# Both heads' scores in the two halves of the array, no moves of q and k, and an earlier gate

## The chip, the cores and the metric

The kernel runs on one core of one Trainium2 chip. The metric is the device time of one execution in microseconds. The time before is the median of three runs, 846.63 us (846.32 to 847.01). A profile of one more execution shows every instruction of the engines (TensorE, VectorE, ScalarE, GpSimd, and SyncE, which issues the transfers) and every transfer.

## The reference

Inputs: q, k and v of 4 batches x 8 heads x 576 tokens x 64 features, all float32. It computes

```python
q, k = rotate(q), rotate(k)                  # rotary embedding by position
scores = q @ k.T / 8                         # for each batch and head, 576 x 576
attn = softmax(scores)                       # with the row's maximum subtracted
x = attn @ v                                 # heads side by side: 4 x 576 x 512
xn = (x - mean(x)) / sqrt(var(x) + 1e-6) * g_ln
x = x + relu(xn @ w_ch1) @ w_ch2             # 512 -> 2048 -> 512
gate = sigmoid(causal_conv5(x, conv_w))      # per channel, zero before the first token
out = (gate * (x @ w_val)) @ w_out
```

## The kernel before

There are two stages, in an order of instructions written out by hand for each engine; semaphores tie the engines together.

**Attention.** Two heads make a pair, and there are 16 pairs. Features lie on the partitions: head 0 of the pair on 0 to 63, head 1 on 64 to 127. For each pair SyncE loads q and k (`load_qk`); GpSimd rotates them (`prepare`: two products with cosine and sine, a sum) and splits the result into a high part, which the fast type fp32r holds, and the remainder as a low part. In `stack`, SyncE then issues nine SBUF-to-SBUF moves that put a head's high part of q on partitions 0 to 63 and its low part on 64 to 127, and each part of k on both halves. With that, four products of 128 rows give a head's scores: every one multiplies high and low q at once with one part of k. The tile `parts` has a single buffer, so the next pair's parts wait until the moves have landed. The first two pairs (`NATIVE`) do plain float32 products of 64 rows on unsplit q and k instead.

A pair has five steps t, each of 128 query rows (the last has 64). For each step and head: the score products into two PSUM banks of that head (`ps_scores`, single buffered); VectorE takes the row maximum (`maxima`); ScalarE takes the exponential and its row sum (`exps`); TensorE transposes the result (`turn`), ScalarE copies head 0's transposes to SBUF and VectorE head 1's and those of the last 64 keys (TAILS); then TensorE multiplies with v (`values`), one head per half of the output partitions, and turns the outputs into token rows (`tokens`). `PE_ORDER`, `ACT_ORDER` and `DVE_ORDER` (from line 44 on) say in which order each engine takes these; work of the pair before is named "last ...". The scores of head 0 of a step wait for head 0's exp of the step before, since they overwrite its banks, and those of head 1 for head 1's:

```python
at_least(pe, probs_ready, UNITS * pair + 2 * t + h - 1)
```

In pairs 14 and 15 VectorE also takes statistics and scales token rows for the first chunk, and in pairs 3 to 11 ScalarE and VectorE split slabs of the weights.

**Chunks.** The 2304 tokens are done in chunks of 512, 512, 512, 512 and 256. In a chunk, step f of 16 does `up` (12 products into `ps_h[f % 2]`) and then the `down` of the step before (12 products, accumulated in four banks `ps_y`). The list `CHUNK` puts in between the gate of the chunk before (`GATE`: split, conv on VectorE, sigmoid, value, gated, project) and the start of the next chunk (statistics, scaling, turn and eviction of its token tiles 0 to 3). Value, project and the turns share two banks, `ps_ring`. `x_tok` holds two token tiles, so tiles 2 and 3 can be loaded only when 0 and 1 have been turned.

Of the kernel before, what the change touches and what calls it, by code (L numbers as in the profile page):

```python
# [13 lines left out]
P = 128  # L14
# [8 lines left out]
NC = S // 2  # L23
# [120 lines left out]
def dve_steps(pair):  # L144
# [13 lines left out]
    if pair == PAIRS:  # L158
# [4 lines left out]
        2: [("conv", 0)], 3: [("sigmoid", 0)], 4: [("conv", 1)], 5: [("sigmoid", 1)],  # L163
        6: [("conv", 2), ("value", 0)], 7: [("sigmoid", 2), ("gated", 0), ("value", 1)],
        8: [("conv", 3), ("gated", 1), ("value", 2)], 9: [("sigmoid", 3), ("gated", 2), ("value", 3)],
        10: [("gated", 3), ("gated parts", 0), ("gated parts", 1)], 11: [("gated parts", 2), ("gated parts", 3)],
        12: [("project", 0), ("project", 1)], 13: [("project", 2), ("project", 3)]}
CHUNK = []
for f in range(FT):
    if f == 15:  # L170
        CHUNK += [("next stats", 2), ("next stats", 3), ("next scale", 2), ("next scale", 3)]
    CHUNK.append(("up", f))
    if f < 2:
        CHUNK += [("residual", 2 * f), ("residual", 2 * f + 1)]
# [12 lines left out]
    CHUNK += [("last " + kind, n) for kind, n in GATE.get(f, [])]  # L187
# [33 lines left out]
def program(nc, qk, v, cos, sin, ident, g_ln, w_ch1, w_ch2, w_val, conv_w, w_out, out):  # L221
# [3 lines left out]
    with ExitStack() as ctx:  # L225
# [28 lines left out]
        with ExitStack() as early:  # L254
# [11 lines left out]
            parts = tile("parts", [P, 4, S], F32R)  # L266
            stacked_qk = [[tile(f"qk{n}{h}", [P, 3, S], F32R) for h in range(2)] for n in range(2)]
# [77 lines left out]
        stacked = [sem(f"stacked{n}") for n in range(2)]  # L345
# [64 lines left out]
        V_LOADS = 3 * 16  # L410
        LOADS = 5 * 16
        STACKS = 9 * 16

        def stacks(pair):

            return STACKS * (pair // 2)

        def prepared_by(pair):

            return 0 if pair < 1 else 3 + 6 * (pair - 1)  # L420
# [48 lines left out]
        def turn_bank(c, t):  # L469
            return ps_ring[t % 2] if c else head_bank[t]  # L470
# [21 lines left out]
        def _(sp):  # L492
# [11 lines left out]
            def load_v(pair):  # L504
                par = pair % 2
                at_least(sp, out_ready, 2 * (pair - 1))
                if pair == 0:
                    sp.wait_ge(cleared_tails, 4)
                sp.dma_start(v_main[par][:, :, :].rearrange("p (t h) d -> p t (h d)", h=2),
                             v[pair * S:pair * S + FULL * P, :].rearrange("(t p) n -> p t n", p=P)).then_inc(v_loaded[par], 16)  # L510
                for h in range(2):
                    sp.dma_start(v_tail[par][h][h * D:(h + 1) * D, :],
                                 v[pair * S + FULL * P:(pair + 1) * S, h * D:(h + 1) * D]).then_inc(v_loaded[par], 16)

            def stack(pair):
                par = pair % 2
                at_least(sp, scores_ready, UNITS * (pair - 1) if pair >= NATIVE + 2 else 0)
                sp.wait_ge(prepared, prepared_by(pair))
                main, tail = slice(0, FULL * P), slice(FULL * P, S)
                for h in range(2):  # L520
                    src = parts[h * D:(h + 1) * D, :, :].bitcast(F32)
                    for n in range(2):
                        dst = stacked_qk[par][h][n * D:(n + 1) * D, :, :].bitcast(F32)
                        if h == 0 and n == 0:
                            moves = [(dst, src[:, 0:3, :])]
                        else:
                            moves = [(dst[:, 0, :], src[:, 3 * n, :])]
                            if h == 0:
                                moves += [(dst[:, 1:3, :], src[:, 1:3, :])]
                            else:  # L530

                                moves += [(dst[:, 1:3, TAIL:S], src[:, 1:3, main]), (dst[:, 1:3, 0:TAIL], src[:, 1:3, tail])]
                        for to, part in moves:
                            sp.dma_start(to, part).then_inc(stacked[par], 16)  # L534

            def double(pair):
# [3 lines left out]
                else:  # L540
                    sp.wait_ge(prepared, prepared_by(pair))
                q, k = own[pair][:, 0, :], own[pair][:, 1, :]
                low, high = slice(0, D), slice(D, P)
                moves = [((high, 0, S), q[low, :]), ((high, S, S + NC), k[low, NC:]), ((low, 0, S), q[high, :]),
                         ((low, S, S + TAIL), k[high, FULL * P:]), ((low, S + TAIL, S + NC), k[high, 0:NC - TAIL])]
                for (to, begin, end), part in moves:
                    sp.dma_start(other[pair][to, begin:end], part).then_inc(doubled[pair], 16)
# [68 lines left out]
            for pair in range(PAIRS):  # L616
# [4 lines left out]
                if NATIVE <= pair + 1 < PAIRS:  # L621
                    stack(pair + 1)
# [60 lines left out]
        def _(pool):  # L683
# [7 lines left out]
            def prepare(pair):  # L691
# [11 lines left out]
                at_least(pool, stacked[1 - par], stacks(pair - 1))  # L703
                pool.tensor_tensor(parts[:, 0:2, :], by_cos[:, :, :], zeros[:, :, :], ALU.add).then_inc(prepared, 1)  # L704
                pool.wait_ge(prepared, before + 4)
                for n in range(2):
                    pool.tensor_tensor(parts[:, 3 - n, :], by_cos[:, n, :], parts[:, n, :].bitcast(F32),  # L707
                                       ALU.subtract).then_inc(prepared, 1)
# [54 lines left out]
        def _(pe):  # L763
            def scores(pair, h, t):
                start, rows = QT[t]
                par = pair % 2
                if t == 0 and h == 0:
                    if pair >= NATIVE:
                        pe.wait_ge(stacked[par], stacks(pair))
                    elif pair == 0:  # L770
                        pe.wait_ge(first_prepared, 6)
                at_least(pe, probs_ready, UNITS * pair + 2 * t + h - 1)
                if pair == 0 and t == 1 and h == 0:
                    pe.wait_ge(first_prepared, 9)
                if pair < NATIVE and t == DOUBLED_FROM[pair] and h == 0:
                    pe.wait_ge(doubled[pair], 5 * 16)
                if pair < NATIVE and t >= DOUBLED_FROM[pair]:

                    for c in range(2):
                        at = h if c == h else 1 - h  # L780
                        half = slice(at * D, (at + 1) * D)
                        if c == h:
                            q = own[pair][half, 0, start:start + rows]
                            k = own[pair][half, 1, 0:NC] if h == 0 else own[pair][half, 1, NC - TAIL:FULL * P]
                        else:
                            q, k = other[pair][half, start:start + rows], other[pair][half, S:]
                        last_one = pe.matmul(ps_scores[h][0:rows, c, 0:NC], q, k, start=True, stop=True)
                    last_one.then_inc(scores_ready, 1)
                    return
                if pair == 0:  # L790

                    q, k = (own[0][h * D:(h + 1) * D, n, :] for n in range(2))
                    spans = [(0, 0, 0, NC), (1, 0, NC, S)] if h == 0 else \
                            [(0, 0, FULL * P, S), (0, TAIL, 0, NC - TAIL), (1, 0, NC - TAIL, FULL * P)]
                    for c, at, begin, end in spans:
# [581 lines left out]
```

## Time and profile before

| | |
|---|---|
| median of 3 runs | 846.63 us |
| profiled execution | 852.31 us, of which the span from first to last instruction is 850.2 |
| TensorE busy | 814.0 us (96%) |
| VectorE, ScalarE, GpSimd busy | 417.9, 307.3, 220.4 us |
| granted TensorE clock, mean | 0.984 |
| transfers | 102.63 MB, 121 GB/s |

Busy TensorE says little: the ends of its pipelined products are modelled, so short waits between products are counted as busy. Lengths of stages are read from the starts of named instructions instead, and the reason of a wait from the instruction that ended last before it.

### The profile page before, as it was taken

The page shows a single profiled execution, that of the slowest core. Times are in us where ns is not written, and L with a number is a line of the kernel's source. Part 1 is how long each engine was busy: PE and PEld are TensorE (multiplying, and loading weights), DVE is VectorE, ACT ScalarE, POOL GpSimd, SP SyncE. Part 2 cuts the span into 40 slices and gives each one's busy share as a digit, 9 for nine tenths or more (in the row PEclk, how much of TensorE's full clock was granted, in tenths as well). Part 3 has the DMA queues.
Part 4 walks back from the last instruction along what each step waited for, and adds up shares of the span by engine and source line. Part 5 has one row for each costly group of instructions (what it writes and reads, how often), then busy time and mean ns, then how long its engine had stood idle before and what let it go on. Part 6 is the DMA issues. An engine that isn't in the chain of part 4 may idle for free.

```text
span 850.2 us, 12235 instructions
## 1 busy us (share of the span) xinstructions
PE 814.0 (96%) x4648; PEld 650.9 (77%) x4648; DVE 417.9 (49%) x767; ACT 307.3 (36%) x668; POOL 220.4 (26%) x144
## 2 busy tenths in 40 slices
PE   7999999999997989999999998999998999999996
PEld 4567667677775768888888886888887888889996
DVE  4667677778764774413454203463213643027406
ACT  2667566677564652211420212210213112132222
POOL 4767777678776000000000000000000000000002
PEclk8999999999998999999999999999999999999999
DMA  6699899989888434332400216000251002030350
GB/s 180 135 212 222 211 243 220 227 223 229 208 202 208 113 89 138 99 125 81 118 0 1 99 38 209 1 1 9 103 187 49 0 1 99 35 139 1 128 219 26
DMA packets 71369, 102.63 MB, mean 121 GB/s; under 512 B 12816, under 2 KB 49808, under 8 KB 68496
## 3 DMA queue, kind: packets, MB, share of 16 engines
q1 hardware_dynamic: 70880, 101.26, 43.5%
q8 instruction: 38, 0.62, 0.3%
q10 hardware_dynamic: 432, 0.59, 0.2%
q14 instruction: 19, 0.16, 0.1%
HBM read 62.53 MB, written 13.63 MB: 90 GB/s over the span
## 4 chain that ended last, share of the span: by engine, by line
PE 66%; SPq 10%; DMA 9%; POOL 9%; DVE 4%; issue 2%; ACT 1%; POOLq 0%; ACTq 0%; DVEq 0%
SPq L534 8%; PE ps_h L914 8%; PE ps_h L912 8%; PE ps_h L913 8%; PE ps_y L914 7%; PE ps_y L913 7%; PE ps_y L912 7%; DMA qk<-parts 5%; PE ps_ring L912 3%; PE ps_ring L913 3%; PE ps_ring L914 3%; PE ps_out L843 3%; POOL parts L707 3%; POOL parts L704 3%; DMA swapped<-in_qk 2%
## 5 line engine op out<-in xcount | busy, mean ns | idle before, releaser
L1258 DVE SCALAR_TENSOR_TENSOR h_lo<-ps_h,h_hi 128x512 fp32r<-128x512 f32 (+1 forms) x80 | 51.0, 638 | 302.8 <-ACT h_hi L1070 302.8
L1070 ACT ACTIVATE h_hi<-ps_h 128x512 fp32r<-128x512 f32 (+1 forms) x80 | 44.5, 556 | 318.7 <-PE ps_h L914 318.4
L1019 ACT ACTIVATE probs<-ps_scores,neg_max 128x576 f32<-128x576 f32 (+1 forms) x160 | 118.2, 740 | 83.2 <-DVE neg_max L1174 82.6
L1174 DVE TENSOR_REDUCE neg_max<-ps_scores 128x1 f32<-128x576 f32 (+1 forms) x160 | 117.4, 749 | 56.7 <-PE ps_scores L804 45.9
L912 PE MATMUL ps_h<-normed_hi,w_hi 128*128 128x512 f32 (+1 forms) x320 | 119.7, 374 | 0.0
L912 PE MATMUL ps_y<-h_hi,w_hi 128*128 128x512 f32 (+1 forms) x320 | 119.6, 374 | 0.0
L913 PE MATMUL ps_h<-normed_lo,w_hi 128*128 128x512 f32 (+1 forms) x320 | 119.2, 373 | 0.0
L914 PE MATMUL ps_h<-normed_hi,w_lo 128*128 128x512 f32 (+1 forms) x320 | 119.2, 373 | 0.0
L914 PE MATMUL ps_y<-h_hi,w_lo 128*128 128x512 f32 (+1 forms) x320 | 118.8, 371 | 0.0
L913 PE MATMUL ps_y<-h_lo,w_hi 128*128 128x512 f32 (+1 forms) x320 | 118.8, 371 | 0.0
L717 POOL TENSOR_TENSOR rstd<-moments,eps 128x1 f32<-128x1 f32 x18 | 4.3, 240 | 381.2 <-DVE moments L1222 380.0
L803 PE MATMUL ps_scores<-qk 128*128 128x288 f32 x280 | 87.1, 330 | 13.7 <-DMA qk<-parts 13.2
L824 PE MATMUL ps_turn<-ident,probs 128*128 128x128 f32 (+1 forms) x640 | 89.6, 268 | 0.8 <-DVE pt L1183 0.7
L824 PEld LDWEIGHTS ps_turn<-ident,probs 128*128 128x128 f32 (+1 forms) x640 | 70.1, 142 | 12.6 <-ACT probs L1019 6.6
L843 PE MATMUL ps_out<-pt,v_main 128*64 128x288 f32 x512 | 78.3, 429 | 0.9 <-DVE pt L1181 0.9
L804 PE MATMUL ps_scores<-qk 128*128 128x288 f32 x280 | 78.5, 299 | 0.0
L914 PEld LDWEIGHTS ps_h<-normed_hi,w_lo 128*128 128x128 f32 x320 | 60.2, 188 | 11.6
L912 PEld LDWEIGHTS ps_y<-h_hi,w_hi 128*128 128x128 f32 x320 | 60.8, 190 | 10.7
L913 PEld LDWEIGHTS ps_y<-h_lo,w_hi 128*128 128x128 f32 x320 | 60.8, 190 | 10.6
L913 PEld LDWEIGHTS ps_h<-normed_lo,w_hi 128*128 128x128 f32 x320 | 60.3, 188 | 11.3
L912 PEld LDWEIGHTS ps_h<-normed_hi,w_hi 128*128 128x128 f32 x320 | 60.3, 188 | 11.1
L914 PEld LDWEIGHTS ps_y<-h_hi,w_lo 128*128 128x128 f32 x320 | 60.7, 190 | 10.4
(139 smaller groups left out, 1259.1 us busy)
## 6 DMA issues: line engine op xcount, KB each, us to landing
raw<-in_qk SPq DMA_DIRECT2D x15, 576.0 KB, 5.7
swapped<-in_qk SPq DMA_DIRECT2D x60, 144.0 KB, 6.1
qk<-parts SPq DMA_DIRECT2D x28, 256.0 KB, 4.6
spare<-in_w_ch SPq DMA_DIRECT2D x13, 512.0 KB, 4.5
qk<-parts SPq DMA_DIRECT2D x14, 432.0 KB, 4.6
qk<-parts SPq DMA_DIRECT2D x42, 144.0 KB, 4.7
v_main<-in_v SPq DMA_DIRECT2D x16, 256.0 KB, 3.2
x_scratch<-tokens SPq DMA_DIRECT2D x16, 256.0 KB, 3.2
```

The lines of the kernel that those rows point to most:

```text
L534: sp.dma_start(to, part).then_inc(stacked[par], 16)
L803: pe.matmul(ps_scores[h][0:rows, c, 0:NC], lhs, stacked_qk[par][h][:, 1, cols], start=True, stop=False)
L804: last_one = pe.matmul(ps_scores[h][0:rows, c, 0:NC], lhs, stacked_qk[par][h][:, 2, cols], start=False, stop=True)
L824: last_one = pe.transpose(ps_turn[g][:, n * P:n * P + rows], p[0:rows, key:key + P], id_sb[0:rows, 0:rows])
L843: last_one = pe.matmul(ps_out[h * D:(h + 1) * D, 0:NC], lhs, pt[:, block_, cols], start=(n == 0), stop=(n == FULL))
L912: pe.matmul(out_, w_hi, hi, start=opens, stop=False)
L913: pe.matmul(out_, w_hi, lo, start=False, stop=False)
L914: return pe.matmul(out_, w_lo, hi, start=False, stop=closes)
L1019: act.activation(p[0:rows, h, :].rearrange("p (c n) -> p c n", c=2), ps_scores[h][0:rows, :, 0:NC], ACT.Exp, bias=neg_max[0:rows, par, t, ...
L1070: act.activation(h_hi[:, f % 2, 0:CHS[c]], ps_h[f % 2][:, 0:CHS[c]], ACT.Relu).then_inc(h_hi_ready, 1)
L1174: dve.tensor_reduce(neg_max[0:rows, pair % 2, t, h:h + 1], ps_scores[h][0:rows, :, 0:NC], AX.XY, ALU.max, negate=True).then_inc(max_ready, 1)
L1258: dve.scalar_tensor_tensor(out=h_lo[:, f % 2, 0:CHS[c]], in0=ps_h[f % 2][:, 0:CHS[c]], scalar=0.0, in1=h_hi[:, f % 2, 0:CHS[c]].bitcast(F3 ...
```

## The change

q and k are no longer moved. The parts of a pair stay where GpSimd writes them, in a tile with two buffers: high parts of q and k, then low parts, head 0 on partitions 0 to 63 and head 1 on 64 to 127. A step's scores are twelve products of 64 rows: for each half of the keys, high x high, high x low and low x high, each for head 0 in the upper half of the array and then head 1 in the lower half. Low x low is left out. Both heads' products stand at head 0's place in the order (head 1's place issues nothing), and wait for both heads' exps of the step before. GpSimd subtracts in one instruction instead of two. The keys of head 1 are no longer taken in another order, so v is loaded in four transfers per pair instead of three, and the first two pairs copy their halves in two moves instead of five.

In the chunks, the gate's steps from the convolution on lie closer: it ends with step 11 instead of 13. Statistics and scaling of tiles 0 and 1 stand at steps 8 and 9 instead of 4 and 5, their turn at 12 instead of 14, statistics of tiles 2 and 3 after `up` of 14. Tile 2 is turned in a bank of `ps_h`, tile 3 in the first ring bank.

```diff
-        2: [("conv", 0)], 3: [("sigmoid", 0)], 4: [("conv", 1)], 5: [("sigmoid", 1)],
-        6: [("conv", 2), ("value", 0)], 7: [("sigmoid", 2), ("gated", 0), ("value", 1)],
-        8: [("conv", 3), ("gated", 1), ("value", 2)], 9: [("sigmoid", 3), ("gated", 2), ("value", 3)],
-        10: [("gated", 3), ("gated parts", 0), ("gated parts", 1)], 11: [("gated parts", 2), ("gated parts", 3)],
-        12: [("project", 0), ("project", 1)], 13: [("project", 2), ("project", 3)]}
+        2: [("conv", 0)], 3: [("sigmoid", 0), ("conv", 1)], 4: [("sigmoid", 1), ("conv", 2), ("value", 0)],
+        5: [("sigmoid", 2), ("gated", 0), ("conv", 3), ("value", 1)], 6: [("sigmoid", 3), ("gated", 1), ("value", 2)],
+        7: [("gated", 2), ("value", 3)], 8: [("gated", 3), ("gated parts", 0), ("gated parts", 1)],
+        9: [("gated parts", 2), ("gated parts", 3)],
+        10: [("project", 0), ("project", 1)], 11: [("project", 2), ("project", 3)]}
...
-    if f == 15:
-        CHUNK += [("next stats", 2), ("next stats", 3), ("next scale", 2), ("next scale", 3)]
     CHUNK.append(("up", f))
...
-    if f == 4:
+    if f == 8:
         CHUNK += [("next stats", 0), ("next stats", 1)]
-    if f == 5:
+    if f == 9:
         CHUNK += [("next scale", 0), ("next scale", 1)]
+    if f == 12:
+        CHUNK += [("next turn", 0), ("next turn", 1)]
     if f == 14:
-        CHUNK += [("next turn", 0), ("next turn", 1)]
+        CHUNK += [("next stats", 2), ("next stats", 3), ("next scale", 2), ("next scale", 3)]
...
-            parts = tile("parts", [P, 4, S], F32R)
-            stacked_qk = [[tile(f"qk{n}{h}", [P, 3, S], F32R) for h in range(2)] for n in range(2)]
+            parts = [tile(f"parts{n}", [P, 2, 2 * S], F32R) for n in range(2)]
...
-            return ps_ring[t % 2] if c else head_bank[t]
+            return (ps_ring[0], ps_ring[1], ps_h[0], ps_ring[0])[t] if c else head_bank[t]
...
-                if NATIVE <= pair + 1 < PAIRS:
-                    stack(pair + 1)
...
-                at_least(pool, stacked[1 - par], stacks(pair - 1))
...
+                at_least(pool, scores_ready, UNITS * (pair - 1) if pair >= NATIVE + 2 else 0)
+                whole = by_cos[:, :, :].rearrange("p c n -> p (c n)")
+                pool.tensor_tensor(parts[par][:, 0, :], whole, zeros[:, :, :].rearrange("p c n -> p (c n)"),
+                                   ALU.add).then_inc(prepared, 1)
                 pool.wait_ge(prepared, before + 4)
...
+                pool.tensor_tensor(parts[par][:, 1, :], whole, parts[par][:, 0, :].bitcast(F32),
+                                   ALU.subtract).then_inc(prepared, 1)
...
-                at_least(pe, probs_ready, UNITS * pair + 2 * t + h - 1)
+                if pair >= NATIVE and h == 0:
+                    pe.wait_ge(probs_ready, UNITS * pair + 2 * t)
+                elif pair < NATIVE:
+                    at_least(pe, probs_ready, UNITS * pair + 2 * t + h - 1)
...
+                if h:
                     return
...
+                    for a, b in ((0, 0), (0, 1), (1, 0)):
+                        for head in range(2):
+                            at = slice(head * D, (head + 1) * D)
+                            last_one = pe.matmul(ps_scores[head][0:rows, c, 0:NC], parts[par][at, a, start:start + rows],
+                                                 parts[par][at, b, S + c * NC:S + (c + 1) * NC],
+                                                 start=(a, b) == (0, 0), stop=(a, b) == (1, 0))
+                            if c == 1 and (a, b) == (1, 0):
+                                last_one.then_inc(scores_ready, 1)
...
+                elif t == 2:
+                    pe.wait_ge(h_lo_ready, FT * c - 1)
                 else:
-                    pe.wait_ge(normed_lo_ready, turned_at(c, t - 2))
+                    pe.wait_ge(normed_lo_ready, turned_at(c, 0))
```

## Rows read from the trace of the kernel before

**Rows 1.** Chain of waits, two pairs' parts: start us, length us, engine, tile, line.
```profile
124.56 2.66 POOL parts L704
127.28 2.80 POOL parts L707 x2
130.68 1.67 SPq L534
...
137.54 3.38 DMA qk<-parts
141.06 2.67 POOL parts L704
```

**Rows 2.** Timeline of TensorE (PE), first score products: start us, length us, instruction, idle before.
```profile
51.07 0.40 PE L803 MATMUL ps_scores<-qk 128*128 128x288 f32 x1 [0.70 <-DMA qk<-parts]
...
101.27 0.38 PE L803 MATMUL ps_scores<-qk 128*64 128x288 f32 x1
...
105.26 0.40 PE L803 MATMUL ps_scores<-qk 128*128 128x288 f32 x1
...
118.20 0.38 PE L803 MATMUL ps_scores<-qk 128*64 128x288 f32 x1
...
304.94 0.35 PE L803 MATMUL ps_scores<-qk 128*64 128x288 f32 x1
```

**Rows 3.** Timeline of TensorE, the two turns of tile 2 in the chunks.
```profile
523.70 1.23 PE L873 MATMUL ps_ring<-ident,x_tok 128*128 128x128 f32 x8 [3.17 <-DVE normed_lo L1232]
...
640.61 1.56 PE L873 MATMUL ps_ring<-ident,x_tok 128*128 128x128 f32 x8 [2.56 <-DVE normed_lo L1232]
```

**Rows 4.** Timeline of TensorE, score products of pair 4, step t=2, and what follows.
```profile
94.98 0.38 PE L803 MATMUL ps_scores<-qk 128*128 128x288 f32 x1
...
95.45 0.30 PE L804 MATMUL ps_scores<-qk 128*128 128x288 f32 x1
...
95.98 0.29 PE L804 MATMUL ps_scores<-qk 128*128 128x288 f32 x1
96.20 1.19 PE L843 MATMUL ps_out<-pt,v_main 128*64 128x288 f32 x8
```

**Rows 5.** Timeline of TensorE, plain float32 products of 64 rows in pair 1.
```profile
39.33 0.40 PE L787 MATMUL ps_scores<-spare 64*128 64x288 f32 x1
39.34 0.64 PE L787 MATMUL ps_scores<-x_tok 64*128 64x288 f32 x2
39.58 0.40 PE L787 MATMUL ps_scores<-spare 64*128 64x288 f32 x1
```

**Rows 6.** Timeline of TensorE, head 0's last score product in steps 0, 1, 3, 4 of pair 4.
```profile
87.29 0.29 PE L804 MATMUL ps_scores<-qk 128*128 128x288 f32 x1
...
92.15 0.30 PE L804 MATMUL ps_scores<-qk 128*128 128x288 f32 x1
...
98.70 0.29 PE L804 MATMUL ps_scores<-qk 128*128 128x288 f32 x1
...
101.75 0.30 PE L804 MATMUL ps_scores<-qk 128*64 128x288 f32 x1
```

**Rows 7.** Timeline of ScalarE (ACT), end of head 1's exp in the five steps of pair 4.
```profile
89.91 0.19 ACT L1019 ACTIVATION_READ_ACCUMULATOR probs<-ps_scores,neg_max 128x1 f32 x1
...
94.64 0.20 ACT L1019 ACTIVATION_READ_ACCUMULATOR probs<-ps_scores,neg_max 128x1 f32 x1
...
98.85 0.20 ACT L1019 ACTIVATION_READ_ACCUMULATOR probs<-ps_scores,neg_max 128x1 f32 x1
...
102.12 0.20 ACT L1019 ACTIVATION_READ_ACCUMULATOR probs<-ps_scores,neg_max 128x1 f32 x1
...
104.97 0.19 ACT L1019 ACTIVATION_READ_ACCUMULATOR probs<-ps_scores,neg_max 64x1 f32 x1
```

**Rows 8.** Instructions of the statistics' line: count, ns shortest/median/longest.
```profile
L1220 DVE BATCH_NORM_STATS2 stats<-x_tok x16: 672/684/695, 281.8 to 672.3; 128x6 f32<-128x512 f32 x16
```

**Rows 9.** Window 638 to 645: length, busy us by engine, clock, DMA share, GB/s.
```profile
638.00:645.00 7.00, 4.45 (x17) 3.62 (x17) 3.74 (x7) 1.17 (x2) 0.76 (x3) 0.76 0.52 135
```

More of the change, by code:

```diff
@@ L344, in program @@
         doubled = [sem(f"doubled{n}") for n in range(2)]
-        stacked = [sem(f"stacked{n}") for n in range(2)]
         scores_ready = sem("scores_ready")
@@ L408, in program @@
         tail_copied = [sem(f"tail_copied{n}") for n in range(2)]
-        V_LOADS = 3 * 16
+        V_LOADS = 4 * 16
         LOADS = 5 * 16
-        STACKS = 9 * 16
-        def stacks(pair):
-            return STACKS * (pair // 2)
         def prepared_by(pair):
-            return 0 if pair < 1 else 3 + 6 * (pair - 1)
+            return 0 if pair < 1 else 3 + 5 * (pair - 1)
         def pieces(chunk, t):
@@ L508, in load_v @@
                     sp.wait_ge(cleared_tails, 4)
-                sp.dma_start(v_main[par][:, :, :].rearrange("p (t h) d -> p t (h d)", h=2),
-                             v[pair * S:pair * S + FULL * P, :].rearrange("(t p) n -> p t n", p=P)).then_inc(v_loaded[par], 16)
                 for h in range(2):
[L512 to L534, printed above, removed]
+                    main, tail = pair * S + h * TAIL, pair * S + (1 - h) * FULL * P
+                    cols = slice(h * D, (h + 1) * D)
+                    sp.dma_start(v_main[par][:, :, :].rearrange("p (t h) d -> p t h d", h=2)[:, :, h, :],
+                                 v[main:main + FULL * P, cols].rearrange("(t p) d -> p t d", p=P)).then_inc(v_loaded[par], 16)
+                    sp.dma_start(v_tail[par][h][cols, :], v[tail:tail + TAIL, cols]).then_inc(v_loaded[par], 16)
             def double(pair):
@@ L541, in double @@
                     sp.wait_ge(prepared, prepared_by(pair))
[L542 to L547, printed above, removed]
+                flat = own[pair].rearrange("p c n -> p (c n)")
+                for h in range(2):
+                    sp.dma_start(other[pair][(1 - h) * D:(2 - h) * D, :],
+                                 flat[h * D:(h + 1) * D, 0:S + NC]).then_inc(doubled[pair], 16)
             def store(pair):
@@ L775, in scores @@
                 if pair < NATIVE and t == DOUBLED_FROM[pair] and h == 0:
-                    pe.wait_ge(doubled[pair], 5 * 16)
+                    pe.wait_ge(doubled[pair], 2 * 16)
+                native, across = slice(h * D, (h + 1) * D), slice((1 - h) * D, (2 - h) * D)
                 if pair < NATIVE and t >= DOUBLED_FROM[pair]:
-                    for c in range(2):
[L780 to L787, printed above, removed]
+                    pe.matmul(ps_scores[h][0:rows, 0, 0:NC], other[pair][across, start:start + rows], other[pair][across, S:],
+                              start=True, stop=True)
+                    pe.matmul(ps_scores[h][0:rows, 1, 0:NC], own[pair][native, 0, start:start + rows],
+                              own[pair][native, 1, NC:], start=True, stop=True).then_inc(scores_ready, 1)
+                    return
@@ L788, in scores @@
+                if pair == 0:
+                    for c in range(2):
+                        last_one = pe.matmul(ps_scores[h][0:rows, c, 0:NC], own[0][native, 0, start:start + rows],
+                                             own[0][native, 1, c * NC:(c + 1) * NC], start=True, stop=True)
                     last_one.then_inc(scores_ready, 1)
                     return
[L790 to L795, printed above, removed]
-                        last_one = pe.matmul(ps_scores[h][0:rows, c, at:at + end - begin], q[:, start:start + rows],
-                                             k[:, begin:end], start=True, stop=True)
-                    last_one.then_inc(scores_ready, 1)
+                if h:
```

12 lines of the change are left out of this document (1 added, 11 removed).

## The prediction

> **What bounds the kernel now.** I read the chain of waits first, then the timelines by engine, then the windows of the later stage. The kernel has two stages: attention (16 pairs of heads, to about 317 us) and the chunks of the feed-forward part. The chain shows what sets a pair's length. GpSimd writes the parts, SyncE issues the nine moves that stack them, the moves land, and only then may GpSimd write the next parts: from 124.56 to 141.06 that circle takes 16.5 us, 6.9 of them between the first issue and the start of the last landing [rows 1]. TensorE's own pace is hardly shorter. Where it is not waiting, its five steps of a pair take 3.99 us (101.27 to 105.26) and 12.94 us (105.26 to 118.20), 16.93 together [rows 2]. With the waits on the moves the 14 pairs from number 2 on take, from their first score product at 51.07 to the first of the last step at 304.94, 253.87 us: 13 whole pairs and four of five steps, some 18.4 a pair [rows 2]. The chunks are bound by TensorE, but for two stalls in front of a turn of token rows, 3.17 and 2.56 us [rows 3].
>
> **The moves go.** Without the nine moves the parts are ready when GpSimd has written them. Its five passes over 128x1152 cost about 2.7 us each (2.66, and 2.80 for two halves, [rows 1]), 13.5 a pair, well under any pace below. The one pass of L707 that replaces two halves is worth nothing, as GpSimd is no longer late; nor does one more v load cost anything, on a queue that has just lost nine issues. At the front, the 0.70 us for which pair 2 waits on its moves go [rows 2]: -0.7. If GpSimd were late after all, a pair could not be shorter than 13.5.
>
> **The products.** A step now has eight products of 288 columns; the change has twelve of 64 rows. Before shows no fp32r product of 64 rows. A 128-row one costs 0.13 us (94.98 to 95.45 is a first slot of 0.21 and two of 0.13; 95.45 to 95.98 four more), ends 0.30 after its start, and the next kind of work starts 0.22 after the last [rows 4]. For two halves side by side the nearest row is fp32 of pair 1: the two heads' products start 0.01 apart and the next couple 0.25 later, which is one half's own rate of two cycles a column [rows 5]. So the bounds of a step's products are six slots of 0.13 (side by side, 0.79) and twelve (one after the other, 1.57). I take six: 1.3 us less TensorE work a pair, 15.6. From the first start to the end of both heads' last products: 0.21 + 4 x 0.13 + 0.30 = 1.03.
>
> **The wait.** This decides. Now head 0's products of step t wait only for head 0's exp of step t-1; head 1's are later in the order. The change issues both at head 0's place and there waits for both heads' exps. Behind the wait stand TensorE's turns and value products; none may pass. So a step can't be shorter than products, two maxima in turn on VectorE, and head 1's exp on ScalarE. I measure that in pair 4, from the end of head 0's last product [rows 4, 6] to the end of head 1's exp with its read of the sum [rows 7]. t=0: 87.58 to 90.10, 2.52. t=1: 92.45 to 94.84, 2.39. t=2: 95.75 to 99.05, 3.30. t=3: 98.99 to 102.32, 3.33. t=4: 102.05 to 105.16, 3.11. Sum 14.65. These hold although head 1's products end later than head 0's now: the time goes to the two maxima, to copies that VectorE has between them, and to ScalarE's copies ahead of an exp. Add per step the 1.03 of the products and 0.05 for TensorE's start (it can start 0.10 after an exp, 105.16 to 105.26 [rows 2, 7]; I take half): 14.65 + 5 x 1.08 = 20.05 us a pair. The lags of t=2 and t=3 hold waits for TensorE's work between the two heads' products, which the new order has elsewhere; I allow 0.3 for them, and take 19.9 between 19.75 and 20.05. The other end of the bounds is TensorE's own 15.6, if these lags did not bind at all.
>
> So the gain of the moves is turned into a longer wait: 14 x 19.9 less the last step (3.11 + 1.08) is 274.4, against 253.87: +20.5. In pairs 14 and 15 VectorE has four statistics of 0.68 each [rows 8], and two scalings, ahead of a head-1 maximum or between the two; they come onto this path, about 3 of them newly: +3. Stage: +20.5 - 0.7 + 3 = +22.8.
>
> A rule of the Trainium skill speaks of the slot. TensorE: Matmul & The Clock Gate, section "Measured speedup vs the span model", gives 3.07x for four row tiles, about three quarters of the ideal; by that, as an estimate, six slots would take 1.03 instead of 0.79 and the sum would be 17 higher. The fp32 couples at 0.25 [rows 5] show no such loss, so the sum above stays without it; the rival below holds the case.
>
> **The chunks.** With the gate in steps 2 to 11 the ring is free at step 12; the turn of tiles 0 and 1 moves from step 14 to 12 and so frees their buffers for the loads of tiles 2 and 3 two steps earlier. Tile 2 is turned in a bank of ps_h, so it waits for no eviction of tile 0, and only tile 3 still does. Both stalls go: -5.7 [rows 3]. After the second one the clock was 0.52 over 638 to 645; 4.45 us of work at half speed are some 2.1 us lost [rows 9]: -2.1. What is late next is TensorE itself. The moved convolutions lie on VectorE beside up and down products; in the last chunk, which is half as wide, three follow each other, and there the value products, moved with them, give the cover; if that fails, a microsecond or two is lost. Stage: -7.8.
>
> **Sum.** +22.8 - 7.8 = +15.0. The profiled execution took 852.31 (span 850.2), so 867.3 for a profiled one after. The median of the runs, 846.63, is 5.7 below the profiled time. Added to it, 15.0 gives 861.6; but if that 5.7 is time in DMA waits, which the new pace doesn't have, it is 867.3. I take 864.
>
> **Rivals.**
> *Faster: the wait hides.* TensorE has turns and value products between the scores, and if the exp is there sooner than I count, only its own pace of 15.6 is left below. From a pair under 18.8 us on (14 x 18.8 - 4 equals 253.87 + 0.7 - 3 + 7.8) the change wins. At 17.5, between the two: 14 x 17.5 - 3.7 = 241.3, so -12.6 - 0.7 + 3 - 7.8 = -18: 829. For it: the moves' waits really go. Against it: each of five lags would have to be 0.2 shorter.
> *The clock falls too.* TensorE would be idle for 4.3 of 19.9 us, most in the two steps of the longest lags (3.30 + 1.08 = 4.38 and 3.33 + 1.08 = 4.41, against 15.6 / 5 = 3.1 of work): 1.3 us each. After longer idle times the granted clock is at the lower level, 1.2 GHz [rows 9]. One fall a pair at 1.5 us, under the 2.1 above, is +20: 884. Against: the waits are shorter than the 2.56 that preceded that fall.
> *Slots of 0.17 instead of 0.13.* The halves run side by side, but weight loads or writes of two banks cost a quarter more: 0.04 x 6 x 70 = +17: 881. The page's figure above would be this case.
> *The halves don't run side by side*, so the change doesn't do what it says: +0.79 x 70 = +55: 919. The fp32 couples speak against it.
> *The stalls of the chunks stay*: 872.
>
> **How the numbers follow.** Forecast 0.60 (its own range 855 to 873), clock 0.10, slower slots 0.08, not side by side 0.04, stalls stay 0.02; faster 0.12; about even (a pair near 18.8) 0.04. The range of 853 to 885 holds the forecast, the clock, the slots and the stalls, 0.80. Below and above lie the faster cases and the one at 919. A difference under 0.2%, 1.7 us, is no difference. Slower 0.84, same 0.04, faster 0.12.
>
> **What would show it.** In the profile after: no moves of q and k in the chain; a pair near 19.9 us from first score product to the next pair's; TensorE's first score product of a step waiting for the exp, longest behind steps 2 and 3 (about 1.3 us each), with VectorE's maxima and ScalarE's exps in the chain; twelve products within 1.1 us; attention ending near 340; no stall at the turn of tiles 2 in chunks 1 and 2. A pair of 17 or less would prove the wait wrong; twelve products in 1.6 us or more the side-by-side slots; a granted clock that falls in every pair would add to the waits.

## The result, and the profile after

| | before | after |
|---|---|---|
| median of the runs | 846.82 us | 870.68 us |
| ratio, 95% interval | | 1.028 [1.022, 1.034] |
| profiled execution, its span | 852.31, 850.17 | 867.85, 866.04 |
| granted clock, mean | 0.984 | 0.994 |
| transfers | 102.63 MB | 77.87 MB |

The change makes the kernel slower, by 15.9 us of span in the profiled executions. Runs of the kernel before spread from 846 to 856 us (granted clock 0.978 to 0.990), so the distance of the medians depends on which of them are met: it was 23.9 us here and 17.1 when both kernels were run again beside the experiments (868.76 against 851.68, ratio 1.022 [1.018, 1.026]).

The page of the changed kernel, its row of the clock by 40 slices and its chain that ended last by engine:

```profile
PEclk9999999999999999999999999999999999999998
PE 80%; ACT 9%; DVE 8%; issue 3%; POOL 0%; ACTq 0%; DVEq 0%; POOLq 0%
```

No transfer and no SyncE stands in the chain any more; ScalarE and VectorE, whose exps and maxima hardly showed before, hold 17% of it. The waits (engine, line, what it waited for: us in total, times, longest) name the same circle; four lines of the changed kernel, then one of the kernel before:

```profile
ACT probs L990 <- DVE neg_max L1145: 85.2, 79, 6.1
DVE neg_max L1145 <- PE ps_scores L771: 65.7, 54, 2.1
PE ps_scores L771 <- ACT probs L990: 41.0, 69, 1.9
POOL parts L673 <- PE ps_scores L771: 21.9, 11, 3.6
...
PE ps_scores L803 <- DMA qk<-parts: 13.2, 7, 5.3
```

Scores wait for an exp, the exp for a maximum, the maximum for scores. The first two waits are old (82.6 us of ScalarE for maxima before); the third is new: before, TensorE's products from pair 2 on waited for the moves, and for exps only 0.5 us in all. GpSimd, which was the start of the old circle [rows 1], now waits itself. Timeline of TensorE in the changed kernel, the score products of pair 6 (start us, length us, instruction, idle before), answering to [rows 2]:

```profile
127.95 1.06 PE L771 MATMUL ps_scores<-parts 64*128 64x288 f32 x12 [0.33 <-ACT probs L990]
131.55 1.06 PE L771 MATMUL ps_scores<-parts 64*128 64x288 f32 x12 [0.48 <-ACT probs L990]
135.04 1.07 PE L771 MATMUL ps_scores<-parts 64*128 64x288 f32 x12 [0.18 <-ACT probs L990]
139.27 1.06 PE L771 MATMUL ps_scores<-parts 64*128 64x288 f32 x12 [0.96 <-ACT probs L990]
143.83 1.01 PE L771 MATMUL ps_scores<-parts 64*64 64x288 f32 x12 [0.86 <-ACT probs L990]
148.24 1.06 PE L771 MATMUL ps_scores<-parts 64*128 64x288 f32 x12 [0.33 <-ACT probs L990]
```

Every step waits for ScalarE. From start to start the steps take 3.60, 3.49, 4.23, 4.56 and 4.41, a pair 20.29; eleven of the thirteen whole pairs from 2 on lie between 20.27 and 20.37. The ends of head 1's exp in the same kernel, from ScalarE's timeline, answering to [rows 7]:

```profile
131.30 0.19 ACT L990 ACTIVATION_READ_ACCUMULATOR probs<-ps_scores,neg_max 128x1 f32 x1
134.79 0.20 ACT L990 ACTIVATION_READ_ACCUMULATOR probs<-ps_scores,neg_max 128x1 f32 x1
139.02 0.19 ACT L990 ACTIVATION_READ_ACCUMULATOR probs<-ps_scores,neg_max 128x1 f32 x1
143.57 0.20 ACT L990 ACTIVATION_READ_ACCUMULATOR probs<-ps_scores,neg_max 128x1 f32 x1
...
147.91 0.19 ACT L990 ACTIVATION_READ_ACCUMULATOR probs<-ps_scores,neg_max 64x1 f32 x1
```

131.30 + 0.19 is 131.49, and the next products start at 131.55; this distance is 0.05 to 0.06 in every step but the first of a pair (0.14). Steps 2, 3 and 4 are the long ones. What lies between products and exp there is seen in step 2, on VectorE and ScalarE of the changed kernel:

```profile
136.13 0.76 DVE L1145 TENSOR_REDUCE neg_max<-ps_scores 128x1 f32<-128x576 f32 x1 [1.41 <-PE ps_scores L771]
136.81 0.68 DVE L1154 COPY pt<-ps_turn 128x512 f32<-128x512 f32 x1
137.41 0.28 DVE L1152 COPY pt<-ps_turn 128x128 f32<-128x128 f32 x1
137.60 0.74 DVE L1145 TENSOR_REDUCE neg_max<-ps_scores 128x1 f32<-128x576 f32 x1
...
137.76 0.40 ACT L1003 COPY o_t<-ps_out 128x288 f32<-128x288 f32 x1
138.38 0.74 ACT L990 ACTIVATE probs<-ps_scores,neg_max 128x576 f32<-128x576 f32 x1 [0.22 <-DVE neg_max L1145]
```

Two copies stand between the two maxima, and a copy of ScalarE between the two exps. In step 3 it is a copy of ScalarE of 0.58 us ahead of head 1's exp; in step 4 both maxima stand behind a copy of VectorE that waits 1.88 us for a turn of TensorE. In the kernel before, only head 1's own products stood behind all this, and they hardly waited. The stages, from TensorE's timeline of the changed kernel: first products of pair 2, of the last step of pair 15, the first of the chunks, and the turn of tile 2 in chunk 1, which answers to [rows 3]; the last row is the first of the chunks in the kernel before:

```profile
46.71 0.40 PE L771 MATMUL ps_scores<-parts 64*128 64x288 f32 x1
...
328.74 1.00 PE L771 MATMUL ps_scores<-parts 64*64 64x288 f32 x12 [0.86 <-ACT probs L990]
...
341.58 0.48 PE L883 MATMUL ps_h<-normed_hi,w_hi 128*128 128x512 f32 x1
...
544.27 0.60 PE L844 MATMUL ps_h<-ident,x_tok 128*128 128x128 f32 x4
...
317.69 0.48 PE L912 MATMUL ps_h<-normed_hi,w_hi 128*128 128x512 f32 x1
```

The front ends 4.36 us earlier (46.71 against 51.07), pairs 2 to 15 take 28.2 more (282.03 against 253.87), and the chunks 8.0 less (866.04 - 341.58 = 524.46; before, 850.17 - 317.69 = 532.48). No idle time stands before the turn. With 0.1 between the stages, the sum is 15.9.

### The profile page after: what moved, and what is told of

The parts are those of the page before. It is cut to its first block, busy times and chain, and to the rows that moved or that the text cites. A ratio compares the mean times of both kernels' runs of the same rounds, so it can differ in the third digit from the quotient of the medians.

```text
span 866.0 us, 12644 instructions
## 1 busy us (share of the span) xinstructions
PE 803.7 (93%) x4924; PEld 627.5 (72%) x4924; DVE 416.0 (48%) x767; ACT 305.5 (35%) x668; POOL 219.2 (25%) x130
## 2 busy tenths in 40 slices
DMA packets 65674, 77.87 MB, mean 90 GB/s; under 512 B 23632, under 2 KB 52176, under 8 KB 62800
## 4 chain that ended last, share of the span: by engine, by line
PE 80%; ACT 9%; DVE 8%; issue 3%; POOL 0%; ACTq 0%; DVEq 0%; POOLq 0%
PE ps_scores L771 8%; PE ps_y L883 8%; PE ps_y L884 8%; PE ps_y L885 8%; PE ps_h L883 8%; PE ps_h L884 8%; PE ps_h L885 8%; ACT probs L990 7%; DVE neg_max L1145 5%; PE ps_turn L793 4%; PE ps_out L812 4%; PE ps_ring L883 3%; PE ps_ring L884 3%; PE ps_ring L885 3%; ACT pt L997 2%
## 5 line engine op out<-in xcount | busy, mean ns | idle before, releaser
L771 PE MATMUL ps_scores<-parts 64*128 64x288 f32 (+1 forms) x840 | 73.5, 306 | 41.0 <-ACT probs L990 41.0
L771 PEld LDWEIGHTS ps_scores<-parts 64*128 64x128 f32 (+1 forms) x840 | 56.7, 174 | 54.3 <-ACT probs L990 48.7
L793 PEld LDWEIGHTS ps_turn<-ident,probs 128*128 128x128 f32 (+1 forms) x640 | 68.1, 141 | 23.5 <-issue 21.1
L812 PE MATMUL ps_out<-pt,v_main 128*64 128x288 f32 x512 | 76.0, 418 | 2.5 <-DVE pt L1152 1.0
```

The lines of the kernel that those rows point to most:

```text
L771: last_one = pe.matmul(ps_scores[head][0:rows, c, 0:NC], parts[par][at, a, start:start + rows], parts[par][at, b, S + c * NC:S + (c + 1) * ...
L793: last_one = pe.transpose(ps_turn[g][:, n * P:n * P + rows], p[0:rows, key:key + P], id_sb[0:rows, 0:rows])
L812: last_one = pe.matmul(ps_out[h * D:(h + 1) * D, 0:NC], lhs, pt[:, block_, cols], start=(n == 0), stop=(n == FULL))
```

## The experiments

**The chunk part alone**, in the kernel before: the edit of `CHUNK`, `GATE` and the bank of tile 2 as in the diff of the change, nothing in attention.

> The kernel before with only the chunk part of the change (gate in steps 2 to 11, tile 2 turned in a bank of ps_h, tiles 2 and 3 loaded earlier). Theory: this part is worth what the changed kernel's chunk stage shows, 532.5 - 524.4 = 8.1 us; the attention stage stays as it was. So about 838.5 us (836.5 to 841), ratio 0.990, the first up product of chunk 0 near 318 us and no idle time ahead of the turn of tile 2 in chunks 1 and 2. Rival (the chunks became shorter only because attention ended with another state of clock or buffers): 845 to 848, with the waits at those turns still there.

Measured: 840.66 us, ratio 0.988 [0.984, 0.993]. The chunk stage takes 524.55 us and the turns of tile 2 follow 0.23 after the product before them. So the term of the chunks stands by itself, and all that is lost is lost in attention. Pair 2 starts at 47.63 here, 3.44 earlier than in the profile of the kernel before, although nothing ahead of it was edited; the experiment on GpSimd's first pass comes back to this.

**The common place alone**, with moves and stacked products kept:

```diff
-                at_least(pe, probs_ready, UNITS * pair + 2 * t + h - 1)
+                if pair >= NATIVE and h:
+                    return
+                if pair >= NATIVE:
+                    pe.wait_ge(probs_ready, UNITS * pair + 2 * t)
...
+                for head in range(2):
```

Head 1's place issues nothing, and the wait at head 0's place is for both heads' exps.

> The kernel before with its moves and its stacked 128-row products, but both heads' products of a step issued together at head 0's place, behind a wait for both heads' exps: the coupling alone, without 64-row products and with the old chunks. Theory (the coupling costs the time): a step is products, two maxima, head 1's exp; sixteen slots instead of twelve side by side, but the moves still cap a pair from below; 19.9 to 20.5 us a pair, +20 to +28, so 867 to 875, and TensorE's first score product of each step starts within 0.15 us of head 1's exp of the step before. Rival (the 64-row products cost it, not the common place): no more than the moves' own 18.4 a pair, 845 to 850.

Measured: 875.84 us, ratio 1.030 [1.024, 1.035]. Timeline of TensorE in this kernel, the first product of pair 6, of its last step and of pair 7:

```profile
127.57 0.37 PE L809 MATMUL ps_scores<-qk 128*128 128x288 f32 x1 [0.33 <-ACT probs L1025]
...
143.05 0.35 PE L809 MATMUL ps_scores<-qk 128*64 128x288 f32 x1 [0.86 <-ACT probs L1025]
...
147.57 0.37 PE L809 MATMUL ps_scores<-qk 128*128 128x288 f32 x1 [0.33 <-ACT probs L1025]
```

A pair takes 20.0 us with the moves still there, and TensorE waits for the exp, not for the moves. The coupling alone makes the loss: pairs 2 to 15 take 277.17 us, 23.3 more than before, of the 28.2 that the change adds. Taking the moves away on top of it gives nothing, as they lie hidden in 20 us. The pair is even 0.28 shorter than in the changed kernel. Head 0's four stacked products end before head 1's, and in step 0 VectorE's first maximum starts 0.80 after the first product (128.37) and not 1.06 after it; this fits steps 0 to 2, which are 0.26, 0.16 and 0.10 shorter, but steps 3 and 4 are 0.1 longer, and no run takes that apart.

**Each head at its own place**, in the changed kernel: the six products of a head behind that head's exp alone.

```diff
-                if pair >= NATIVE and h == 0:
-                    pe.wait_ge(probs_ready, UNITS * pair + 2 * t)
...
+                at_least(pe, probs_ready, UNITS * pair + 2 * t + h - 1)
...
+                at = slice(h * D, (h + 1) * D)
...
-                        for head in range(2):
-                            at = slice(head * D, (head + 1) * D)
...
```

> The changed kernel, but each head's six 64-row products at that head's own place in the order, behind its own exp: no coupling, and so the two halves of the array no longer side by side. Theory (the coupling costs the time): TensorE's own pace bounds, 16.93 a pair less 5 x 4 x 0.13 for eight products becoming... a head's four stacked products become six of 64 rows, so 5 x 2 x 2 x 0.13 = 2.6 more: 19.5 a pair against 20.27, -0.75 x 14 = -10, so about 860 (855 to 865); score products hardly wait for exps. Rival (64-row fp32r products are slow in themselves, or the lags of maxima and exps bind in any order): 868 to 873, with the waits for exps still there.

Measured: 867.32 us, ratio 1.018 [1.012, 1.024], between the two expectations. The score products wait for exps no more (0.1 us in all), and five pairs take 19.46 as worked out. The other eight, those with weight slabs, take 20.55. In them VectorE's subtraction of a slab meets a pass of GpSimd; three rows of this kernel's timelines, the first VectorE's:

```profile
128.91 3.14 DVE L1173 SCALAR_TENSOR_TENSOR w_lo<-spare,g_ln,w_hi 128x512 fp32r<-128x512 f32 x1
...
128.34 3.16 POOL L673 TENSOR_TENSOR parts<-raw,zeros 128x1152 fp32r<-128x1152 f32 x1 [2.10 <-PE ps_scores L765]
...
141.89 1.05 PE L765 MATMUL ps_scores<-parts 64*128 64x288 f32 x6
```

The same subtraction takes 0.74 where no pass runs. So the time of this kernel has a second cause beside the one in question; the missing waits and the 19.46 of the clean pairs are what answers it. The last row shows the price of leaving the halves: six products of one head take the 1.05 us that twelve of both take side by side.

**New orders for products that come in couples**, in the changed kernel: turns of step t-1 right behind the scores of step t, copies behind both maxima, sums and tokens later; VectorE's slab subtractions move with the copies. The core of it, for TensorE and VectorE:

```diff
-    ("scores", 1, 2), ("last values", 1, 2), ("last values", 1, 3), ("last values", 1, 4),
-    ("turn", HEAD1, 1),
-    ("scores", 0, 3), ("turn", TAILS, 1), ("turn", HEAD0, 1),
...
+    ("scores", 1, 2), ("turn", TAILS, 1), ("turn", HEAD1, 1), ("turn", HEAD0, 1),
+    ("last values", 1, 2), ("last values", 1, 3), ("last values", 1, 4),
...
-    ("scores", 1, 1),
-    ("scores", 0, 2), ("turn", HEAD1, 0), ("turn", TAILS, 0),
-    ("scores", 1, 2), ("turn", HEAD1, 1),
...
+    ("scores", 1, 1), ("turn", TAILS, 0), ("turn", HEAD1, 0),
+    ("scores", 0, 2),
+    ("scores", 1, 2), ("turn", TAILS, 1), ("turn", HEAD1, 1),
```

> The changed kernel with its three orders written anew for products that come in couples: the turns of step t-1 right behind the scores of step t, VectorE's copies behind both heads' maxima instead of ahead of or between them, sums and output tokens later. Nothing else is changed. Theory (a step is products, maxima and head 1's exp in a row, and everything that stands between these adds to it): lags of about 2.4 in each step, 5 x (2.4 + 1.1) = 17.5 a pair, -2.75 x 14 = -38, so about 829 (822 to 838), faster than the kernel before as well. Rival 1 (the lags come from the engines' own lengths, the order of copies hides behind them): 865 to 870. Rival 2 (turns right behind the scores wait for the exps' bf16 or for the copies of their banks): values become late, 840 to 860, with idle time ahead of value products.

Measured: 837.03 us, ratio 0.984 [0.979, 0.988]. Nine of thirteen pairs take 17.7 with lags of 2.36 to 2.38, and the loss turns into a gain; the 0.2 over the expected 17.5 is step 3, which waits for TensorE's own values until 0.29 after the exp. Four pairs are longer, 18.3 to 20.3; the longest holds a fall of the granted clock to its lower level at 81.9, behind such a meeting. Rows of this kernel in pair 6, VectorE and then GpSimd:

```profile
132.47 2.64 DVE L1166 SCALAR_TENSOR_TENSOR w_lo<-spare,g_ln,w_hi 128x512 fp32r<-128x512 f32 x1
135.03 1.41 DVE L1131 TENSOR_REDUCE neg_max<-ps_scores 128x1 f32<-128x576 f32 x2
...
131.92 2.64 POOL L649 TENSOR_TENSOR raw<-raw,cos 128x1152 f32<-128x1152 f32 x1 [2.36 <-DMA swapped<-in_qk]
134.51 3.08 POOL L650 TENSOR_TENSOR swapped<-swapped,sin 128x1152 f32<-128x1152 f32 x1
```

VectorE's subtraction starts 0.55 after GpSimd's pass has started and ends 0.55 after that pass has ended (134.56); the maxima behind it come a microsecond late, and the next pass of GpSimd is longer too.

**The copies of one step**, in the changed kernel:

```diff
-    ("scores", 0, 2), ("turn", HEAD1, 0), ("turn", TAILS, 0),
-    ("scores", 1, 2), ("turn", HEAD1, 1),
+    ("scores", 0, 2),
+    ("scores", 1, 2), ("turn", HEAD1, 0), ("turn", TAILS, 0), ("turn", HEAD1, 1),
```

> The changed kernel with one shift in VectorE's order: the two copies of the turns of step 0 that stood ahead of head 1's maximum of step 2 now stand behind it. Theory (every copy between the two maxima is on the path of a step, because both heads' next products wait for head 1's exp): step 2 falls from 4.22 to about 3.50 us; the copies come 0.7 later, and if their readers bear that, a pair is 19.55 instead of 20.27, 14 x 0.7 = 10 us less, 860 against the changed kernel's 870 (ratio to before 1.012 to 1.018). If the values of step 1 wait for the copies, step 3 takes up to 0.5 of it back: 864 to 867. Rival (the copies are hidden, and step 2's length comes from TensorE): no change, 868 to 872.

Measured: 864.45 us, ratio 1.017 [1.013, 1.021], against 868.76 for the changed kernel beside it. Step 2 falls to 3.90, not to 3.50, a pair to 19.96. The copies were on the path, but the next thing was late 0.4 behind them; ScalarE's rows of this kernel:

```profile
140.94 0.19 ACT L990 ACTIVATION_READ_ACCUMULATOR probs<-ps_scores,neg_max 128x1 f32 x1
141.13 0.40 ACT L1003 COPY o_t<-ps_out 128x288 f32<-128x288 f32 x1
141.43 0.75 ACT L990 ACTIVATE probs<-ps_scores,neg_max 128x576 f32<-128x576 f32 x1
```

Both maxima were done at 140.93; the copy of the outputs keeps head 1's exp back. The expectation had not named it: the time falls into its 864 to 867, but not for the reason given there, as step 3 stays at 4.55.

**GpSimd's passes at a set time**, on the kernel with the new orders:

```diff
+                if pair == 1:
+                    pool.wait_ge(first_prepared, 9)
+                if pair >= NATIVE + 2:
+                    pool.wait_ge(scores_ready, UNITS * (pair - 2) + 7)
```

> The kernel with the three orders written anew, with two waits added on GpSimd: its first pass over pair 1 behind VectorE's preparation of pair 0, and its first pass over each pair from 4 on behind head 0's scores of step 3 two pairs earlier, so that its five passes (13.2 of 17.7 us) lie outside the stretch in which VectorE rounds a weight slab. Theory (VectorE's slab subtraction takes 0.74 us alone and 2.2 to 3.1 beside GpSimd's passes, and what it takes longer stands ahead of the next maximum): all sixteen of them at 0.74 to 1.1, no pair over 17.9, 14 pairs in 245 instead of 249.4; with 2 us of the front, about 830 to 832 (ratio to before 0.975 to 0.981). Rival (the long pairs come from the clock or from DMA): 836 to 838 with pairs of 18.3 to 20.3 still there. Other risk: GpSimd is late with the parts and the pair grows beyond 17.9: over 840.

Measured: 828.08 us, ratio 0.974 [0.971, 0.978], the fastest of all, and its runs lie within a microsecond (827.88 to 828.80). Rows of TensorE's timeline in this kernel, three steps of a pair and the next pair's first, then a slab on VectorE and the pass that now waits:

```profile
115.49 1.05 PE L761 MATMUL ps_scores<-parts 64*128 64x288 f32 x12 [0.20 <-ACT probs L980]
118.95 1.06 PE L761 MATMUL ps_scores<-parts 64*128 64x288 f32 x12 [0.27 <-ACT probs L980]
122.45 1.06 PE L761 MATMUL ps_scores<-parts 64*128 64x288 f32 x12 [0.18 <-ACT probs L980]
...
133.19 1.06 PE L761 MATMUL ps_scores<-parts 64*128 64x288 f32 x12 [0.21 <-ACT probs L980]
...
125.67 0.74 DVE L1170 SCALAR_TENSOR_TENSOR w_lo<-spare,g_ln,w_hi 128x512 fp32r<-128x512 f32 x1
...
127.38 2.63 POOL L653 TENSOR_TENSOR raw<-raw,cos 128x1152 f32<-128x1152 f32 x1 [4.31 <-PE ps_scores L761]
```

All thirteen pairs take 17.68 to 17.73; pairs 2 to 15 take 244.28, as expected (245), 5.1 less than with the new orders alone; pair 2 starts 3.6 earlier. The long pairs are gone with the long subtractions, so the clock and the transfers were not their cause. Half of the slabs still take 1.4 to 1.7 beside the end of a pass, which the expectation had not allowed, in a step with room for it. The mean granted clock is 0.996, and pair 2 starts at 44.67.

**GpSimd's first pass later**, in the kernel before:

```diff
+                if pair == 1:
+                    pool.wait_ge(first_prepared, 9)
```

> The kernel before, with one wait added: GpSimd's first pass over pair 1 starts only behind VectorE's last addition of pair 0's preparation. Nothing else is changed. Theory (the 4.4 us by which the changed kernel was earlier at pair 2 are no gain of the moves, but a meeting of VectorE's 448-column addition with GpSimd's pass: 2.61 us beside it, 0.62 ahead of it): the addition takes 0.62, pair 2 starts at 46.7 to 48.5 instead of 51.07, and the kernel is 2 to 3.5 us faster, ratio 0.996 to 0.998. Rival (the front's gain came from the moves that went): the addition may become short, but pair 2 stays at 50 to 51 and the time within 1 us.

Measured: 852.18 us, ratio 1.001 [0.998, 1.004]: no difference, so the expected gain is not there. First two rows of the kernel before (GpSimd, VectorE), where the two meet:

```profile
11.62 2.61 POOL L695 TENSOR_TENSOR raw<-raw,cos 128x1152 f32<-128x1152 f32 x1 [9.76 <-DMA swapped<-in_qk]
12.11 2.61 DVE L1168 TENSOR_TENSOR tokens<-raw,swapped 128x448 f32<-128x448 f32 x1
```

Then the kernel with the wait (VectorE, GpSimd, TensorE at pair 2):

```profile
12.82 0.62 DVE L1170 TENSOR_TENSOR tokens<-raw,swapped 128x448 f32<-128x448 f32 x1
13.62 2.61 POOL L697 TENSOR_TENSOR raw<-raw,cos 128x1152 f32<-128x1152 f32 x1 [11.76 <-DVE tokens L1170]
...
48.72 0.49 PE L805 MATMUL ps_scores<-qk 128*128 128x288 f32 x1 [2.20 <-DMA qk<-parts]
```

The addition is 2 us shorter, but GpSimd starts 2 us later, and pair 2 then waits 2.20 for its moves, where it waited 0.70 [rows 2]; the clock falls behind that wait (48.9 to 52.3). Pair 2 starts 2.35 earlier, and the profiled execution is 2.2 shorter, but the medians of 12 and 17 runs show nothing of it.

Other runs tell the two parts of the front better. With the chunk part alone and with the common place alone, moves and front are those of the kernel before, but the addition happened to be short: pair 2 starts at 47.63 and 47.48, and waits for its moves 0.05 and not at all. With each head at its own place the moves are gone, but the addition is long: pair 2 starts at 50.35, 0.72 earlier than before. All four profiles have 6.8 to 6.9 us at the lower clock ahead of pair 2. Rows of VectorE and TensorE, with the chunk part alone and then with each head at its own place:

```profile
11.48 0.62 DVE L1170 TENSOR_TENSOR tokens<-raw,swapped 128x448 f32<-128x448 f32 x1
47.63 0.40 PE L803 MATMUL ps_scores<-qk 128*128 128x288 f32 x1
...
12.03 3.06 DVE L1132 TENSOR_TENSOR tokens<-raw,swapped 128x448 f32<-128x448 f32 x1
50.35 1.41 PE L765 MATMUL ps_scores<-parts 64*128 64x288 f32 x12
```

So the short addition goes with some 3.5 us at the front (0.6 of them from an earlier start of VectorE's work), and taking the moves away is worth 0.7 beside the long addition and, as the waits tell, next to nothing beside the short one.

**Moves and stacked products with the new orders**, the coupling and the chunk part: it differs from the kernel of the new orders by the moves, the products and what belongs to them alone.

> The kernel before with its moves and stacked 128-row products, but with the new orders, both heads' products in one place behind both exps, and the change's chunk part: against the kernel with the orders alone (837.0, ratio to before 0.984, a clean pair 17.70) it differs by the moves and the products alone. Theory (once the orders fit the couples, the moves' circle of 16.5 to 18.9 us a pair would be the next bound, so taking them away is worth something only now): 18.3 to 19 a pair, 14 x 0.6 to 1.3 = 8 to 18 us more, 845 to 855. Rival (a step of products, maxima and exp bounds it as well, and with stacked products it is even shorter, since head 0's scores end 0.4 earlier): 17.2 to 17.7 a pair, 830 to 838, and the removal of the moves would be worth nothing in either order.

Measured: 844.48 us, ratio 0.991 [0.987, 0.995], against 0.984 of the new orders without moves; the two intervals touch. The stage is plainer: pairs 2 to 15 take 253.86, some 18.4 each, against 249.42, and TensorE waits 10.7 us for moves, eight times, as ahead of pair 6:

```profile
123.41 0.40 PE L795 MATMUL ps_scores<-qk 128*128 128x288 f32 x1 [0.62 <-DMA qk<-parts]
```

The circle of the moves is the floor again. With coupled products, taking them away is worth something only once the orders bring a pair below it: 4.4 us of the stage here, where four pairs of the kernel without moves were lengthened by meetings, and 0.7 a pair against its clean 17.7.

**The changed kernel again**, as the base of its neighbours:

> The changed kernel as it is, beside the others on the same chip, as their base: 866 to 874, ratio to before 1.022 to 1.034. No theory is told apart by it alone.

Measured: 868.76 us, ratio 1.022; a pair takes 20.3 as in the first profile, and pair 2 starts at 48.54 with the clock at its lower level (1.2 GHz) from 15.0 to 25.2, where the first profile had it from 16.3 to 19.7.

## Why the prediction was right, and where its sizes were off

*The wait.* Right, and the step that decided. The five lags from the last product's end to head 1's exp are 2.48, 2.38, 3.10, 3.44 and 3.26 in pair 6 of the changed kernel, 14.66 together; the prediction read 14.65 from the kernel before [rows 4, 6, 7], where ten of the fourteen pairs have 14.65 to 14.67. It had taken 19.9 us a pair and 20.29 came. The 0.15 that it allowed for waits moved elsewhere did not come, starts after the exps and the products themselves make another 0.2. Over 13.8 pairs that is 5.4 us too little, the largest error of the sum. One reading was wrong, without harm: the 0.10 between the exp at 105.16 and the products at 105.26 is no release, since that product waits for head 0's exp only; the 0.05 taken from it is what the trace after shows, but by luck. TensorE's waits behind steps 2 and 3 were 0.96 and 0.86, not 1.3 each, and 2.8 a pair, not 4.3, so its own work, as far as modelled ends tell, is nearer 17.5 than 15.6 a pair; as the lags bound, this changed nothing in the sum.

*Stats of pairs 14 and 15.* Sized at 3, measured 1.7: pair 14 takes 21.09 and the four steps of pair 15 take 16.78, 0.8 and 0.9 above the regular ones. A meeting that was not foreseen added 0.6 in pair 11: a slab's subtraction of 2.87 us beside a pass of GpSimd.

*The moves.* Right that the front was to gain, and at -0.7: -0.72 where the moves went and the addition stayed long. But -4.36 came in the profile of the changed kernel, and most of it is not the change's. The front of the kernel before held a second thing that the prediction did not see, the addition of 2.61 us; where it was short, pair 2 came some 3.5 earlier with the moves still there. That this addition is short in the changed kernel is a matter of who starts first: it was 0.62 in the kernels where VectorE started ahead of GpSimd (11.48 against 11.76, 11.43 against 12.05, 11.89 against 12.20), and 2.6 to 3.1 where GpSimd was ahead, by as little as 0.02. The edit does not set it. The clock at the start has a part too: with a short addition again, but 10.2 us at the lower level instead of 3.4, the repeated run of the changed kernel started pair 2 at 48.54.

*The products.* Right: the last of the twelve starts 0.77 after the first, and both heads end 1.06 after it, against 1.03 forecast. The slower slots did not come. They were an estimate from the 3.07x that the Trainium skill gives for four row tiles (TensorE: Matmul & The Clock Gate, "Measured speedup vs the span model"); the trace shows two halves without that loss.

*The chunks.* -7.8 forecast, -8.0 measured, and by themselves -7.9 in the first experiment. Both stalls and the fall of the clock behind the second are gone.

*The rivals.* The hidden wait fell with the first pair. After the front the clock did not fall until 852 in the profile of the changed kernel, though TensorE waits 0.2 to 1.0 five times a pair; in the kernel before it fell at 88.4, 160.1, 269.3 and 641.4, and in the repeated run of the changed one once, at 305.1.

The errors, +5.9 in the pairs with the meeting, -1.3 in the statistics, -3.7 at the front, nearly cancel: 15.0 forecast for the difference of the profiled executions, 15.9 measured in span, 15.5 in time (867.85 against the 867.3 forecast). That the profiled time came out so near is in part luck, as most of the front's 3.7 is not the change's. The median came out 6.7 above the 864 forecast, at 870.68, inside its own range of 855 to 873. That step, from the profiled time to the median, had the wrong sign: the profiled execution lay above the runs before (852.31 against 846.32 to 850.47), and the prediction took part of that off, but afterwards it lay at their lower end (867.85 against 867.85 to 875.65).

What stays open: what sets how long the clock is at its lower level at the start (up to 13.7 us in these profiles), beside which the front of the same kernel moved by 2 us; and whether the new orders would gain as much with each head at its own place, which was not run.

## What to carry to other kernels

Issuing two consumers' products together couples their chains: measure, before it, the lag from one's product to the other's last consumer, and read from the order what stands in between, since all of it comes onto the path. When a wait is taken away, its gain shows only if the next bound is lower; here the orders had to be written for couples first, and then the same products gave 837 instead of 869, and 828 once GpSimd's passes were timed as well. Two engines that meet by chance in time make a kernel's pairs uneven; one more wait that sets the time of the engine with slack can be a gain.

## What the runs showed of the hardware

Two VectorE operations with more than one input in SBUF did not run beside GpSimd's passes. The subtraction of a slab took 0.74 us alone and 2.3 to 3.1 when it started soon after a pass had started, the addition at the front 0.62 and 2.6 to 3.1; they then ended about 0.5 after that pass. The Trainium skill (SBUF — State Buffer, "Who interferes with whom") says that a VectorE instruction with two SBUF inputs and a GpSimd instruction that reads SBUF contend, that the pair of ports they share is an exclusive lock, and that the order of issue decides who blocks. The traces agree, down to a lead of 0.02 us (12.01 against 12.03: 3.06 us for the addition); the maxima, which read PSUM, kept their 0.75 beside the passes.

Six fp32r products of 64 rows in one half take 1.05 us, and twelve alternating between two halves 1.06: here the second half cost nothing.
